# A two-layer network behind a Fourier transform: the first weights folded by the parity of their rows, with copies on ScalarE and VectorE; 96-row input loads; the last mirrored rows stored first

### Which function is being tuned?

```python
def reference(x, moe_w_in, moe_w_out, moe2_w_in, moe2_w_out):      # x: 2 x 3008 x 256, all float32
    X = np.fft.fft(x, axis=1)                                      # over 3008 = 47 * 64 positions
    x = np.fft.fft(X, axis=2).real.astype(np.float32)              # over 256 columns
    x = x.reshape(6016, 256)
    h = x @ moe_w_in                                               # 256 x 2048
    g = np.where(h >= 1, h, np.where(h <= -1, 0.0, (h + 1) ** 2 / 4))
    x = g @ moe_w_out                                              # 2048 x 256
    h = x @ moe2_w_in                                              # 256 x 2048
    return np.maximum(0.01 * h, h) @ moe2_w_out                    # 2048 x 256
```

### Which lines change?

The diff has five parts.

- Folding by parity of rows: the weights are loaded so that partition p holds rows 2p and 2p+1, and the even and the odd rows are multiplied with their own table of 128 columns. A quarter takes two float32 products in place of four. What comes out has to be put together from halves of both products: ScalarE copies 64 partitions of one and VectorE 64 partitions of the other into `wi_raw`, VectorE copies the result into the high parts (`fold_high`), GpSimd subtracts for the low parts (`fold_low`).
- All four quarters are multiplied ahead of stage 2 of the first tile, into eight banks; the copies of the last two stand in slots 0 and 1 (`COPY_SLOT`), behind the first stage 2, and the high and low parts in slots 0, 2 and 4.
- `fold_z`, which combines columns of z by pairs for every half tile, now combines by fours: three VectorE operations in place of two, one on GpSimd (`z_minus`), two small copies on ScalarE in place of one.
- Input chunks of the first batch are loaded as 96 rows in one transfer instead of 64 and 30 in two, without the wait for the zeroed rows, which TensorE now waits for; two of seven warm-up products are left out.
- In the last block of the last tile the mirrored rows' products are taken first and their rows are stored ahead of the others.

```diff
-CW = 2 * P + 1
-XCUT = 64
-WARM = 7
+CW = P + 1
+PAD, XCUT = 96, 64
+WARM = 5
...
 LOOPS = TILES - 3
 SHARED = {TILES // 2 - 1: 2, TILES - 1: 0}
 W2_SLOT = {15: 0, 17: 1, 20: 2, 22: 3, 24: 4, 26: 5, 28: 6, 30: 7}
-FOLD_SLOT = {1: (2, 0), 2: (2, 1), 4: (3, 0), 6: (3, 1)}
+COPY_SLOT = {0: 2, 1: 3}
+FOLD_SLOT = {0: 1, 2: 2, 4: 3}
...
+        ab = [sb(f"ab{q}", [P, 2, 2, P], F32) for q in range(2)]
...
-        r_row = sb("r_row", [1, PAIRS], F32)
+        r_row = sb("r_row", [P, PAIRS], F32)
...
-            def load_x_top(c):
+            def load_x(c):
                 bt, i, b = c // NCH, c % NCH, c % NCH
                 if bt == 1:
                     sp.wait_ge(st1_done, i + 1)
-                sp.dma_start(x_raw[b][0:XCUT, :, :], x_v[bt * NB:bt * NB + XCUT,
-                                                         i * CH:(i + 1) * CH, :]).then_inc(x_in[b], 16)
-
-            def load_x_rest(c):
-                bt, i, b = c // NCH, c % NCH, c % NCH
-                if bt == 0:
-                    sp.wait_ge(x_pad[b % 2], b // 2 + 1)
-                sp.dma_start(x_raw[b][XCUT:NB, :, :], x_v[bt * NB + XCUT:(bt + 1) * NB,
-                                                          i * CH:(i + 1) * CH, :]).then_inc(x_in[b], 16)
-
-            def load_x(c):
-                load_x_top(c)
-                load_x_rest(c)
+                for r0, r1 in ((0, PAD),) if bt == 0 else ((0, XCUT), (XCUT, NB)):
+                    sp.dma_start(x_raw[b][r0:r1, :, :], x_v[bt * NB + r0:bt * NB + r1,
+                                                            i * CH:(i + 1) * CH, :]).then_inc(x_in[b], 16)
...
-            load_x_top(0)
             for c in range(NCH):
-                if c + 1 < NCH:
-                    load_x_top(c + 1)
-                load_x_rest(c)
-            sp.dma_start(c_raw[:], coltf.rearrange("(k p) c -> p k c", p=P)).then_inc(c_in, 16)
+                load_x(c)
...
@@ -304,22 +300,24 @@
             load_wi(2)
             for c in range(NCH):
                 store_first(c)
+            load_wi(3)
+            store_m(0)
             sp.wait_ge(first_out, 16 * NCH)
             for q in range(2):
                 load_z(q, q, 0)
-            store_m(0)
+            store_m(1)
             store_stage1(0)
             store_stage1(1)
             load_m(0)
+            load_m(1)
             load_wo(0)
-            store_m(1)
             store_stage1(2)
-            load_wi(3)
-            load_m(1)
+            store_m(2)
...
 
             def store_shared(tile):
                 k2 = SHARED[tile]
-                sp.wait_ge(y2_act, tile + 1)
-                sp.dma_start(out_v[:, k2 * D:(k2 + 2) * D],
-                             y_out[:, 0:2, :].rearrange("p r d -> p (r d)")).then_inc(y_written, 16)
+                n = 2 if k2 > 0 else 1
+
+                def rows():
+                    sp.wait_ge(y2_act, tile + 1)
+                    sp.dma_start(out_v[:, k2 * D:(k2 + 2) * D],
+                                 y_out[:, 0:2, :].rearrange("p r d -> p (r d)")).then_inc(y_written, 16)
+
+                if tile < TILES - 1:
+                    rows()
                 sp.wait_ge(y2_dve, tile + 1)
-                n = 2 if k2 > 0 else 1
                 for b in range(BATCH):
                     sp.dma_start(out_v[b * R1:(b + 1) * R1, (R2 - 1 - k2) * D:(R2 - 1 - k2 + n) * D],
                                  y_out[(1 - b) * R1:(2 - b) * R1, 2:2 + n, :].rearrange("p r d -> p (r d)")).then_inc(y_written, 16)
+                if tile == TILES - 1:
+                    rows()
 
             def slot(g, j, bt):
-                if FOLD_SLOT.get(g - 2, (0, 0))[1] == 1:
-                    store_m(FOLD_SLOT[g - 2][0])
+                if g == 2:
...
-                if FOLD_SLOT.get(g - 3, (0, 0))[1] == 1:
-                    load_m(FOLD_SLOT[g - 3][0])
+                if g == 6:
+                    load_m(3)
...
-                    sp.wait_ge(z_fold, m - 1)
-                    sp.wait_ge(z_edge, m - 1)
+                    sp.wait_ge(z_sum, m - 1)
...
-                nc.gpsimd.memset(x_raw[b][R1:P, :, :], 0.0).then_inc(x_pad[1], 1)
+                nc.gpsimd.memset(x_raw[b][PAD:P, :, :], 0.0).then_inc(x_pad[1], 1)
...
+            def fold_low(t):
+                pool.wait_ge(fold_hi, t + 1)
+                for kind, hi, lo in ((0, w1e_hi, w1e_lo), (1, w1o_hi, w1o_lo)):
+                    last = nc.gpsimd.tensor_tensor(part(lo, t), part(wi_raw[:, kind, :], t), f32(part(hi, t)),
+                                                   ALU.subtract)
+                last.then_inc(fold_lo, 1)
+
+            def z_minus(m, q, tile):
+                pool.wait_ge(z_sum, m + 1)
+                if tile > 0:
+                    pool.wait_ge(st2_done, m - 1)
+                out4 = zf[q][:].rearrange("p g (h c) -> p g h c", h=2)
+                nc.gpsimd.tensor_tensor(out4[:, :, ::-1, R1 + 1:P], ab[q][:, :, :, 1:R1], ab[q][:, :, :, P - 1:R1:-1],
+                                        ALU.subtract).then_inc(z_diff, 1)
+
+            fold_low(0)
+            for q in range(2):
+                z_minus(q, q, 0)
...
+                if g in FOLD_SLOT:
+                    fold_low(FOLD_SLOT[g])
...
 
 
-            def fold_w(t, kind):
-                if t == 0 and kind == 0:
+            def fold_w(t):
+                if t == 0:
                     pe.wait_ge(c_in, 16)
-                if kind == 0:
-                    pe.wait_ge(wi_in[t], 16)
-                if t == 2 and kind == 0:
-                    pe.wait_ge(x1_lo_done, 1)
-                    pe.wait_ge(xm_in, 16)
-                elif t == 3:
-                    pe.wait_ge(fold_lo, 5 + kind)
-                cols = slice(kind * P, (kind + 1) * P)
+                pe.wait_ge(wi_in[t], 16)
+                if t > 1:
+                    pe.wait_ge(s1_copied, NCH + t - 3)
                 for k in range(2):
-                    last = mm(p_fold[t == 1][kind][:], c_raw[:, k, cols], wi_raw[:, k, t * 512:(t + 1) * 512],
-                              start=(k == 0), stop=(k == 1))
-                last.then_inc(fold_done, 1)
+                    mm(p_fold[t][k][:], c_raw[:, k, 0:P], wi_raw[:, k, t * 512:(t + 1) * 512], start=True,
+                       stop=True).then_inc(fold_done, 1)
 
             pe.wait_ge(zeros_done, 1)
             for i in range(WARM):
...
             for c in range(NCH):
...
+                fold_w(t)
 
...
                 pe.wait_ge(z_fold, m + 1)
+                pe.wait_ge(z_diff, m + 1)
                 pe.wait_ge(z_edge, m + 1)
                 if q == 0 and not first:
                     pe.wait_ge(x1_hi_done, 2 * tile)
                     pe.wait_ge(x1_lo_done, 2 * tile)
                     if tile == 1:
-                        pe.wait_ge(fold_lo, 2 * QUARTERS)
                         pe.wait_ge(xm_in, 16)
                     else:
                         pe.wait_ge(r_done, tile - 1)
                 elif q == 0:
-                    pe.wait_ge(fold_lo, 2)
+                    pe.wait_ge(fold_even, 1)
+                    pe.wait_ge(fold_odd, 1)
                 for bt in range(2):
                     even, odd, real = zf[q][:, bt, 0:P], zf[q][:, bt, P:D], tw[q][:, bt, R1:P]
...
+            pe.wait_ge(fold_odd, 2)
             for grp in range(GROUPS):
                 q, bt = grp // 2, grp % 2
-                last = mm(p_y1[0][:, grp * R1:(grp + 1) * R1],
-                          zf[q][:, bt, P:P + 1].to_broadcast([P, P]), tw[q][:, bt, R1:P], start=True, stop=True)
+                last = mm(p_h2[:, grp * R1:(grp + 1) * R1],
+                          zf[q][:, bt, P + R1:P + R1 + 1].to_broadcast([P, P]), tw[q][:, bt, R1:P], start=True, stop=True)
...
+                    if n2 == UNITS - 1:
+                        ps, rows, r = groups2.pop()
+                        mm(ps, g2_hi[n2 % 2][:, rows], wo2_hi[:, f, :], skip=True)
+                        mm(ps, g2_hi[n2 % 2][:, rows], wo2_lo[:, f, :], skip=True)
+                        pe.wait_ge(g2_lo_done, UNITS)
+                        mm(ps, g2_lo[n2 % 2][:, rows], wo2_hi[:, f, :], stop=True, skip=True).then_inc(mirror_done, 1)
...
                     if g < FB and f % 4 == 0:
-                        pe.wait_ge(fold_lo, max(f // 2 + 2, 4))
+                        pe.wait_ge(fold_lo, f // 4 + 1)
+                    if g == 0:
+                        pe.wait_ge(fold_even, 2)
+                    if g == 1:
+                        pe.wait_ge(xm_in, 16)
...
-                    if g in FOLD_SLOT:
-                        fold_w(*FOLD_SLOT[g])
...
             def edge(m, q, tile):
-                act.wait_ge(z_in[q], 16 * (tile + 1))
+                act.wait_ge(z_sum, m + 1)
                 if not (tile == 0):
                     act.wait_ge(st2_done, m - 1)
-                nc.scalar.copy(zf[q][:, :, 0:D:P], z[q][:, :, 0:D:P]).then_inc(z_edge, 1)
+                nc.scalar.copy(zf[q][:, :, 0:P:R1], ab[q][:, :, :, 0])
```

(145 more changed lines are left out.)

3 lines of the change are left out of this document (1 added, 2 removed).

### What did one profiled run look like?

The page is one execution under the profiler, slowest core; times in us unless marked ns, Lnnn a source line. Parts: engine busy times, 40 slices in busy tenths (PEclk is TensorE's granted clock), DMA queues, the critical chain, the costliest instruction groups (busy, mean ns, idle before and its releaser), DMA issues.

```text
span 1005.3 us, 16115 instructions
## 1 busy us (share of the span) xinstructions
PE 997.5 (99%) x6022; PEld 879.1 (87%) x6022; DVE 623.6 (62%) x1099; ACT 614.1 (61%) x1112; POOL 266.5 (27%) x204
## 2 busy tenths in 40 slices
PE   9999999999999999999999999999999999999998
PEld 4677888888898898888888889889889888989998
DVE  1888666666656666665666666665666666566532
ACT  4778666556656656655655655665665665565554
POOL 1123553222222222222222222222222222223220
PEclk9999999999999999999999999999999999999999
DMA  8883110100200100200100010010020010010000
GB/s 230 259 248 110 58 43 7 53 1 6 53 1 7 53 2 6 53 1 1 40 20 1 6 54 1 6 53 2 6 53 1 6 54 1 1 27 1 1 22 17
DMA packets 25260, 39.27 MB, mean 39 GB/s; under 512 B 3439, under 2 KB 16634, under 8 KB 25182
## 3 DMA queue, kind: packets, MB, share of 16 engines
q1 hardware_dynamic: 25182, 38.25, 13.3%
HBM read 25.76 MB, written 12.47 MB: 38 GB/s over the span
## 4 chain that ended last, share of the span: by engine, by line
PE 96%; DVE 1%; DMA 1%; ACT 1%; issue 0%; SPq 0%; ACTq 0%; DVEq 0%
PE p_h L464 25%; PE p_y2a L464 14%; PE p_y2b L464 14%; PE p_eo L464 13%; PE p_y1a L464 13%; PE p_y1b L464 13%; PE p_se L464 1%; PE p_so L464 1%; DVE h L949 1%; DMA alternating_sums<-m_row 1%; DMA x_raw<-x 0%; DMA stage_scratch<-wraw 0%; DVE g_lo L888 0%; DVE e_full L924 0%; DVE h L895 0%
## 5 line engine op out<-in xcount | busy, mean ns | idle before, releaser
L426 POOL TENSOR_TENSOR g_lo<-g,g_hi 128x512 fp32r<-128x512 f32 x176 | 228.6, 1299 | 623.9 <-DVE g_lo L888 621.1
L771 ACT ACTIVATE g<-p_h 128x512 f32<-128x512 f32 (+1 forms) x184 | 109.6, 596 | 329.7 <-PE p_h L464 329.7
L924 DVE SCALAR_TENSOR_TENSOR e_full<-xm,w1m,p_eo 128x256 f32<-128x256 f32 x183 | 87.8, 480 | 314.9 <-PE p_eo L464 314.8
L949 DVE SCALAR_TENSOR_TENSOR h<-a,h 128x512 f32<-128x512 f32 (+1 forms) x192 | 236.6, 1232 | 0.3 <-ACT a L763 0.3
L464 PE MATMUL p_h<-y_hi,wi_hi 128*128 128x512 f32 (+1 forms) x368 | 144.3, 392 | 0.8 <-ACT y_hi L786 0.8
L464 PE MATMUL p_h<-y_hi,wi_lo 128*128 128x512 f32 (+1 forms) x368 | 144.0, 391 | 0.0
L464 PE MATMUL p_h<-y_lo,wi_hi 128*128 128x512 f32 (+1 forms) x368 | 142.2, 392 | 0.0
L757 ACT ACTIVATE a<-h,half 128x512 f32<-128x512 f32 (+1 forms) x192 | 136.9, 713 | 3.1 <-DVE h L895 3.1
L888 DVE TENSOR_TENSOR g_lo<-h,g_hi 128x512 fp32r<-128x512 f32 (+1 forms) x192 | 132.8, 692 | 6.0 <-ACT g_hi L749 4.4
L778 ACT CAST g_hi<-g 128x512 fp32r<-128x512 f32 (+1 forms) x192 | 117.6, 612 | 5.4
L763 ACT ACTIVATE a<-a 128x512 f32<-128x512 f32 (+1 forms) x192 | 119.1, 620 | 0.0
(11 more groups left out here) (126 smaller groups left out, 2058.1 us busy)
## 6 DMA issues: line engine op xcount, KB each, us to landing
z<-stage_scratch SPq DMA_DIRECT2D x24, 256.0 KB, 3.6
out<-y_out SPq DMA_DIRECT2D x42, 128.0 KB, 2.3
x_raw<-x SPq DMA_DIRECT2D x16, 256.0 KB, 5.2
tw<-twid SPq DMA_DIRECT2D x24, 128.0 KB, 3.5
stage_scratch<-s SPq DMA_DIRECT2D x8, 384.0 KB, 3.9
wi_raw<-w_in SPq DMA_DIRECT2D x4, 512.0 KB, 8.1
wo_raw<-w_out SPq DMA_DIRECT2D x4, 512.0 KB, 6.8
wraw<-w_in SPq DMA_DIRECT2D x4, 512.0 KB, 4.7
```

What stands on the lines that cost most here:

```text
L426: nc.gpsimd.tensor_tensor(g2_lo[l2 % 2][:, 0:w], g2[l2 % 2][:, 0:w], f32(g2_hi[l2 % 2][:, 0:w]), ALU.subtract).then_inc(g2_lo_done, 1)
L771: nc.scalar.activation(g2[n2 % 2][:, 0:w], h2_bank(n2)[:, 0:w], ACT.Prelu, alpha=0.01).then_inc(g2_done, 1)
L924: nc.vector.scalar_tensor_tensor(e_full[n % 2][:], xm[:], w1m[:, f:f + 1], eo_bank(n)[:, 0:PAIRS], ALU.mult, ALU.add).then_inc(e_done, 1)
L949: nc.vector.scalar_tensor_tensor(h1[m % 4][:, 0:w], a1[m % 2][:, 0:w], 1.0, h1[m % 4][:, 0:w], ALU.min, ALU.max).then_inc(g1_done, 1)
```

### How fast was the old version?

| | before |
|---|---|
| median of 3 executions | 1007.36 us (1006.66 to 1008.02) |
| the profiled execution | 1007.11 us, its span 1005.3 us |
| TensorE matmul (PE) busy | 997.5 us, 99% |
| VectorE (DVE) busy | 623.6 us, 62% |
| ScalarE (ACT) busy | 614.1 us, 61% |
| GpSimd (POOL) busy | 266.5 us, 27% |
| one 128x512 subtraction on GpSimd, mean of 176 | 1.30 us |
| one 128x512 subtraction on VectorE, mean of 192 | 0.69 us |

### Faster or slower?

The edit cost 0.63% of the run time.

The changed kernel takes 1013.66 us (median of 6, 1012.19 to 1014.84) beside 1006.77 us for the kernel before, measured with it: ratio 1.0063, 95% interval 1.0053 to 1.0073. It is slower. The profiled execution is the fastest of the six, 1012.19 us with a span of 1010.2 us, so its trace shows 5 us of loss.

What follows compares the result with a forecast made beforehand. TensorE was taken to set the pace nearly everywhere, 99% busy. Terms 3 + 0.6 - 0.6 + 0.5 = 3.5 us saved gave 1003.9 us, range 1001.0 to 1006.8.

Steps and rivals of the forecast that it cites:

- What TensorE saves: First-tile folding: eight folds of 1.72 us, 13.8 us, become 6.9 us; the gain is 6.9 us leaving slots 1 to 6.
- 4 us of the 6.9 given back in the first tile: Slots 1 to 6: TensorE waits for h1 or g_lo from VectorE, giving back 4 us; about 3 us kept.
- the strongest way to the other side: Slots 0 to 4: VectorE's copies beside GpSimd's subtractions delay first hidden blocks by all TensorE saves; no gain, 1007.5 us.
- VectorE keeps about as much folding work: First-tile slots: half copies, then high parts, replace VectorE's folding at similar size; GpSimd adds some 2.6 us per quarter.
- Stage 2's chain grows: Stage 2's wait for zf, 0.85 us: a third VectorE operation, GpSimd's and ScalarE's lengthen the chain, about 0.6 us lost.
- the added small operations fit into idle time: Steady tiles: the added small operations were claimed to fit into idle time; no term in the sum.
- 0.6 us for the start: Kernel start: two fewer warm-up products give 1.6 us at most, about 0.6 us since x loads fill the queues.
- 0.5 for the end: Kernel end: mirrored rows stored first save about 0.5 us.

### Why was the prediction wrong?

The prediction was 1003.9 us, faster; the kernel takes 1013.66 us beside 1006.77. (A block is one of the 16 groups of hidden units of a tile; block 0 is the first of the first tile.) The main cause is that 6.9 us of TensorE work were taken out of the first tile, where TensorE was busy all the time but VectorE and ScalarE nearly so too, and were paid for with work that then ended last: VectorE's and GpSimd's part of the new fold, and the longer chain that combines z. (ScalarE's new copies were left out in no run, so their share is not shown.) With both taken away, and the rest of the change kept, the kernel took 1006.09 us, 7.6 us less.

The two traces add up as follows at the last block of the first layer, which starts 4.6 us later than before: z landed 1.5 us earlier, its chain up to block 0 took 1.9 us longer, blocks 0 to 7 took 2.35 us longer in spite of 6.9 us of TensorE work saved there, and the way from block 7 to block 27, over the first tile boundaries, 1.8 us.

- **What TensorE saves.** Two float32 products per quarter instead of four: 0.86 us in place of 1.72 for one parity. The step was right. In all, TensorE's matmuls are busy for 2.3 us less, the clock fall included; of two kernels whose clock stayed at 1.0, the one with the old fold had them busy for 997.0 us and the one with the new fold, its later copies and z chain left out, for 992.2, 4.8 us less.
- **4 us of the 6.9 given back in the first tile, by waits for `h1` or `g_lo`.** TensorE did wait for these, and for `g_hi`. This is the first term that failed, by size. From block 0 to block 7 the kernel before took 21.56 us and the changed one 23.91: all of the 6.9 us are given back and 2.35 us more, 9.2 us. The reason was named in the prediction, VectorE's copies beside GpSimd's subtractions, as the strongest way to the other side, but at 1007.5 us it was priced as break-even. The rows that carried the sum showed it: VectorE 4.93 us and ScalarE 4.68 us busy of 5. Two ends of it were not added up. First, "VectorE keeps about as much folding work" was too low: a copy of half the partitions isn't half a copy. 64x512 from PSUM took 0.69 us, as long as the old subtraction of 128x512, and with six casts of 0.41 on top it is 5.2 us, where five subtractions, 3.6 us, stood from 29.5 us on. Second, VectorE's own operations stretch: beside GpSimd's new subtractions the 128x512 min/max took 1.77 us instead of 0.68. (The 2.87 us beside a 128x1024 subtraction is not new in kind: there `g_lo` took 1.85 us in the kernel before.) With GpSimd's new subtractions left out, these blocks took 2.4 us less, and the kernel 1012.12 us. With VectorE's fold work out as well they took 6.3 us less, although that kernel's time, 1011.22 us, showed only 2.4 us of it; with z combined as before, leaving both out was worth 4.5 us there.
- **Stage 2's chain grows, about 0.6 us lost, and in the steady tiles "the added small operations fit into idle time".** The second term that failed. Each half tile went from two VectorE operations to three, plus one of 0.95 us on GpSimd, and VectorE's next sum of z, beside GpSimd's, stretched from 0.43 to 0.94 us. Ahead of stage 2 TensorE waited 1.45 and 0.56 us instead of 0.85, although z had landed 1.5 us earlier; from VectorE's first operation on z to block 0 it took 5.47 us instead of 3.53. In the loop of later tiles it does fit, block starts from 27 to 191 keep the same distance of 4.6 us; but around the first boundaries between tiles, where VectorE lay on the chain of waits, 1.8 us more were lost, 1.5 of them by this chain. With z combined as before, the kernel took 1009.2 us, 4.5 us less. By the time this is the largest single share. The traces show 1.9 and 1.5 us of it, 3.4 us; it was forecast as 0.6.
- **The clock.** The prediction did not consider it. In the kernel before, TensorE's longest gap in the first tile was 0.85 us and the clock stayed at 1.0. In the changed one TensorE stood idle for 2.3 us from 33.4 us on, and the clock was 0.5, its lower level of 1.2 GHz, from 35 to 41.9 us. VectorE had no gap there, so little is lost in that run. In two variants whose profiled run had the fall from 30 or 31 to 37 or 38 us, where TensorE is first in line, block 0 started 2.5 and 3.2 us later than in the changed kernel's profile: 0.8 and 1.3 us of it lay in stage 1 already, and 1.6 us in stage 2 at the lower clock. With eleven filler products the clock stayed up until 47 us, blocks 0 to 7 took 23.93 us beside 23.91, and the time was 1013.3 us. So the clock, like the end of stage 1, scatters the runs; it is a consequence of the waits, not the main cause.
- **The other parts.** Forecast at 0.6 us for the start and 0.5 for the end. Alone they give 1.75 us (1005.35 beside 1007.1), 1.2 us of it ahead of block 0, twice the forecast. In the last block the mirrored products now wait for g_lo, which costs 0.37 us; the stores behind it gave back 0.1 us in the changed kernel and 0.45 in the one with the other parts alone, so of the 0.5 us at the end 0.1 us came at best.
- **The full gain was not to be had.** Even with the cost of the fold on VectorE and GpSimd taken away, the kernel was not faster than with the other parts alone, 1006.09 beside 1005.35 us. The next in line ended last: ScalarE stood still for 3.65 us ahead of the splitting of `wo_raw`, whose load had not landed, and TensorE for 1.47 and 0.68 us behind it. From 56 to 60 us the queues are full (share 1.02). But earlier they are not: in the changed kernel SyncE waited 4.6 us ahead of the store of one copied row, and from 32 to 34 us the queues' share was 0.09 where it had been 0.92. The loads behind it did not need that row. No run moved them, so whether another order gives more of the saved 6.9 us stays open. What is left of the 8.3 us that the new fold costs (1013.66 less the 1005.35 us of the other parts alone), 0.7 us, was not taken apart.

The Trainium skill bears on the two VectorE prices. Its page "GPSIMD Engine Reference", section "Specifications", says that GpSimd shares its SBUF interfaces with VectorE and contends with instructions that have two SBUF inputs. The traces agree, 0.68 us against 1.77, and a copy from PSUM that ran beside GpSimd kept its 0.69 us. Its page "VectorE: DVE Perf Modes", section "Why PSUM operands drop a tier", says that float32 from PSUM gets no faster mode; here such a copy of 64 partitions took 0.69 us, the cast of 128 partitions from SBUF 0.41.

### What carries over to other kernels?

Where one engine is busy all the time and two others are so for eight or nine tenths of it, work taken from the first is worth only the gap to the second; moving it there was a loss here. Add up the new queue of each engine for the stretch, with its operations at the length they have beside GpSimd, before counting a saved matmul. And when the engine that was never idle begins to wait, look at its clock before blaming the wait alone, and then check by experiment whether it ended last.

### What did the runs show of the hardware?

- VectorE's operations with two SBUF inputs waited out a GpSimd subtraction that was under way: a 128x512 min/max of 0.68 us took 1.77 us beside a subtraction of 128x512 and 2.87 us beside one of 128x1024 that took 2.40, and in both cases ended 0.55 us after it. It went the other way too: a GpSimd subtraction that began during `g_lo` took 1.73 us instead of 1.28. VectorE's operations with a PSUM input kept their length beside GpSimd (the 64x512 copy 0.69 us, `h` from `p_eo` 0.42).
- The number of partitions did not set the length: ScalarE's copy from PSUM took 0.58 us for 64x512, the cast of 128x512 0.59.
- In each profiled run of the changed kernel and of the experiments on it, but for the one with both the z chain and the fold work out, the clock fell once or twice to 0.5 for 3 to 7 us in the first 75 us, after gaps of 0.4 to 2.3 us that lay close together. In the two kernels with the old fold it didn't, nor in the one with both out, which had gaps of 0.27 to 0.74 us between 27 and 38 us and one of 1.47 us at 60.
